# The experts of a routed layer on 240 slots instead of 256 where every expert fits

## The chip, the cores and the metric

The kernel runs on one core of a Trainium2 chip. Its time is that of one execution on the device, in microseconds; the one given is the median of three. The engines of the core are named PE (TensorE, matrix products), ACT (ScalarE), DVE (VectorE), POOL (GpSimd) and SP (SyncE, which here only starts transfers). They run their own programs and wait for each other through semaphores.

## What is computed

Three layers in a row over 1,536 tokens of width 384: a linear attention with decaying state, a dense layer, and a layer of eight experts, in which each token goes to the expert with the largest logit. Only the last matters here. Cut from the reference (`capacity` is 384):

```python
logits = x @ w_gate
expert_idx = np.argmax(logits, axis=1)
...
for i in range(N):
    e = expert_idx[i]
    if counts[e] < capacity:
        disp[e, counts[e]] = x[i]
        pos[i] = counts[e]
        counts[e] += 1
        keep[i] = True
h = np.maximum(np.einsum('ecd,edf->ecf', disp, w1), 0.0)
y = np.einsum('ecf,efd->ecd', h, w2)
...
out[i] = gate_w[i] * y[expert_idx[i], pos[i]]
```

`w1` is 384 x 1024 for each expert and `w2` is 1024 x 384.

## The kernel before

Attention, the dense layer and the routing come first (to about 325 us of the span). The routing writes every token's row with its gate weight and its number into a table in HBM, `dispatched`, 384 slots for each expert; the slots are filled from the first on. Then the experts run one after the other, as `expert(e, is_wide)` on every engine.

An expert has 384 slots, cut into three pieces of 128. `BASE` is two pieces, 256 slots. A count of the tokens of each expert, taken on the chip (`wide`, in the item "count"), says whether any has more than 256. If none has, all engines take a branch in which every expert works on the first two pieces only (`is_wide` is None); otherwise they take a wide branch, in which each expert's third piece hangs on its own flag. The stationary operand of a product is 128 columns, the moving one is what streams.

One expert in the narrow branch:

- **Up phase** (PE, `expert_up`, line 1302): for each of eight tiles f of the hidden width, 3 pieces of the input width times 3 products, so 72 matmuls. The factor 3 is there because each float32 number is held as a high and a low float32r part: high x high, high x low and low x high. The weights `w_hi`, `w_lo` are stationary, the slots `xe_hi`, `xe_lo` stream: 256 columns. ACT turns each tile into `hs_hi` by a relu out of the bank (`relu`, line 623), DVE writes `hs_lo` (`hidden_lo`, line 979).
- **Rows of the next expert** (`rows_in`): PE waits for the load `xs` and transposes two pieces (six transposes, line 1282), DVE copies them into `xe_hi` and `xe_lo` (lines 966, 968).
- **Down phase** (PE, `expert_down`, line 1315): for each of the two pieces 24 matmuls, now with the slots `hs` stationary (128 columns) and the weights streaming (384 columns). DVE scales the result into `yo`, which lies in `xa` (`scale`, line 990), and POOL scatters its rows to the output.
- **Weights of the next expert but one**: SP loads them as float32 into `stage0` (`w1`) and `stage1` (`w2`), 1,536 KB each. ACT writes the high part (line 618), DVE the low part (`split`, line 959), four pieces per matrix, between the other work: the splits of `w1` in the up phase, those of `w2` around the scales.

The order on each engine is that of the code. On SP the order of `load_expert` and the load of `xs` is:

```python
for e in range(E):
    if e:
        load_expert(e)
    if e >= 2:
        sp.wait_ge(s_yo, (e - 1) * SC)
...
    sp.dma_start(xs[:, e % 2], disp[e * CAP:(e + 1) * CAP, :]...
```

`load_expert` waits, through `s_lo`, for the fourth split (`w1`) and the eighth split (`w2`) of the expert before: the stage buffer must be empty. All these loads go through one queue, q1. `s_yo` counts the scales of the expert that used the buffer `xs` before.

Of the kernel before, what the change touches and what calls it, by code (L numbers as in the profile page):

```python
# [12 lines left out]
ALU = mybir.AluOpType  # L13
# [3 lines left out]
P = 128  # L17
# [9 lines left out]
DM = H * D  # L27
# [11 lines left out]
E = 8  # L39
# [4 lines left out]
SC = CAP // P  # L44
SB = 2
BASE = SB * P
ROW = DM + 2
FAR = float(1 << 20)
LEVELS = 7
# [132 lines left out]
def build(nc, f_in, qkk_in, v_in, w_in, w_out, w_out_t, w_gate, w1, w2, consts, out):  # L182
    ctx = ExitStack()
    with ctx:
# [35 lines left out]
        wide = sb("wide", [1, E + 1], I32)  # L220
        most = sb("most", [1, 1])
# [7 lines left out]
        yo = xa  # L229
# [273 lines left out]
        def _(act):  # L503
# [116 lines left out]
            def expert(e, is_wide):  # L620
                def relu(f, c0, c1):
                    act.wait_ge(*((s_eh, e * NF2 + f + 1) if f < NF2 else (s_eh3, (e - 1) * NF2 + f + 1)))
                    nc.scalar.activation(hs[0][:, f % NF2, c0:c1], up_bank[f % 4][:, 0:c1 - c0], ACT.Relu  # L623
                                         ).then_inc(s_er, 1)

                if e:
                    act.wait_ge(s_ey3, e)
                    act.wait_ge(s_ey, e * SB)
                for f in range(NF2):
                    relu(f, 0, BASE)  # L630
                    if f % 2 and e + 1 < E:
                        split(e + 1, f // 2)
                if e + 1 < E:
                    for i in range(4, 8):
                        split(e + 1, i)

                def last_slots():
                    for f in range(NF2, 2 * NF2):
                        relu(f, BASE, CAP)

                def no_last_slots():
                    act.wait_ge(s_er, (2 * e + 1) * NF2)
                    act.sem_inc(s_er, NF2)

                if is_wide is None:
                    no_last_slots()
                else:
                    with act.If(is_wide[e] != 0):
                        last_slots()
                    with act.Else():  # L650
                        no_last_slots()
# [73 lines left out]
        def _(dve):  # L725
# [250 lines left out]
            def hidden_lo(e, f, c0, c1):  # L976
                n = 2 * e * NF2 + f
                dve.wait_ge(s_er, n + 1)
                vec.scalar_tensor_tensor(hs[1][:, f % NF2, c0:c1], up_bank[f % 4][:, 0:c1 - c0], 0.0,
                                         hs[0][:, f % NF2, c0:c1].bitcast(FP32), ALU.max, ALU.subtract  # L980
                                         ).then_inc(s_hl if f < NF2 else s_hl3, 1)

            def expert(e, is_wide):

                def scale(c):
                    n = e * SC + c
                    dve.wait_ge(*((s_ey, e * SB + c + 1) if c < SB else (s_ey3, e + 1)))
                    if n >= 2:
                        dve.wait_ge(s_out[n % 2], 16 * (n // 2))
                    vec.tensor_scalar(yo[:, n % 2, 0:DM], [b5, b2][n % 2][:, 0:DM], xs[:, e % 2, c, DM:DM + 1],  # L990
                                      None, ALU.mult).then_inc(s_yo, 1)

                def ahead(i):
                    if e + 1 < E:
                        split(e + 1, i)

                if e == 0:
                    rows_in(0)
                if e:
                    dve.wait_ge(s_ey3, e)  # L1000
                    dve.wait_ge(s_ey, e * SB)
                for f in range(NF2):
                    hidden_lo(e, f, 0, BASE)
                    if f % 2:
                        ahead(f // 2)
                if e + 1 < E:
                    rows_in(e + 1)
                dve.wait_ge(s_xs[e % 2], 16 * (e // 2 + 1))
                if e >= 2:
                    for i in range(2):  # L1010
                        dve.wait_ge(s_out[i], 16 * ((e - 1) * SC // 2))
                vec.tensor_copy(tok[:, e % 2], xs[:, e % 2, :, DM + 1]).then_inc(s_tk, 1)
                for c in range(SB):
                    ahead(4 + 2 * c)
                    ahead(5 + 2 * c)
                    scale(c)
                def last_slots():
                    dve.wait_ge(s_te3, e + 1)
                    copy_slots(e, SB, b0, min(e + 2, E) * SB + e, s_xe3)
                    for f in range(NF2, 2 * NF2):  # L1020
                        hidden_lo(e, f, BASE, CAP)
                    scale(SB)

                def no_last_slots():
                    dve.wait_ge(s_yo, e * SC + SB)
                    dve.sem_inc(s_xh, 1)
                    dve.sem_inc(s_xe3, 1)
                    dve.sem_inc(s_hl3, NF2)
                    dve.sem_inc(s_yo, 1)

                if is_wide is None:
                    no_last_slots()
                else:
                    with dve.If(is_wide[e] != 0):
                        last_slots()
                    with dve.Else():
                        no_last_slots()

            def run(items, unsafe, base=0):
                for item in items:  # L1040
                    if item[0] == "gate":
                        gate(item[1])
                    elif item[0] == "flag":
                        find_flag(item[1])
                    elif item[0] == "mix":
                        mix(item[1])
                    elif item[0] == "grow" and not unsafe:
                        grow(item[1])
                    elif item[0] == "scores" and unsafe:
                        general(item[1], base)  # L1050
                    elif item[0] == "scores":
                        scores(item[1])
                    elif item[0] == "state":
                        state(item[1])
                    elif item[0] == "x":
                        x(item[1])
                    elif item[0] == "w_in":
                        split_in(item[1])
                    elif item[0] == "w_out":
                        split_out(item[1])  # L1060
                    elif item[0] == "up":
                        up(item[1])
                    elif item[0] == "gate_weights":
                        gate_weights()
                    elif item[0] == "x2_vec":
                        x2(item[1])
                    elif item[0] == "choice":
                        choice(item[1])
                    elif item[0] == "place":
                        place(item[1])  # L1070
                    elif item[0] == "count":
                        dve.wait_ge(s_cnt, 1)
                        vec.reduce_max(most[:], b4[0:1, CNT:CNT + E], axis=AX.X).then_inc(s_most, 1)
                        vec.tensor_scalar(wide[:, 0:E], b4[0:1, CNT:CNT + E], float(BASE), None, ALU.is_gt
                                          ).then_inc(s_wide, 1)
                        dve.wait_ge(s_most, 1)
                        vec.tensor_scalar(wide[:, E:E + 1], most[:], float(BASE), None, ALU.is_gt).then_inc(s_wide, 1)
                    elif item[0] in ("split", "lo"):
                        split(*item[1:])

# [24 lines left out]
        def _(pe):  # L1105
# [197 lines left out]
                                  xe[b][:, e % 2, kc, c0:c1], start=(kc == 0 and a == b), stop=(kc == KC - 1 and a == 1))  # L1303
                last.then_inc(s_eh if c0 == 0 else s_eh3, 1)

            def expert_down(e, c):
                n = e * SC + c
                if n >= 2:
                    pe.wait_ge(s_yo, n - 1)
                w = [x[:].rearrange("p (c n) -> p c n", c=NF2) for x in wts[e % 2][1]]  # L1310
                for f in range(NF2):
                    if c == 0:
                        pe.wait_ge(s_hl, e * NF2 + f + 1)
                    for a, b in parts:
                        last = mm([b5, b2][n % 2][:, 0:DM], hs[a][:, f, c * P:(c + 1) * P], w[b][:, f],  # L1315
                                  start=(f == 0 and a == b), stop=(f == NF2 - 1 and a == 1))
                last.then_inc(s_ey if c < SB else s_ey3, 1)

            def expert(e, is_wide):
# [2 lines left out]
                pe.wait_ge(s_lo, 8 * e + 4)  # L1322
                pe.wait_ge(s_xe, (e + 1) * SB)
                for f in range(NF2):
                    expert_up(e, f, 0, BASE)
                if e + 1 < E:
                    rows_in(e + 1)
                for c in range(SB):
                    if c == 0:
                        pe.wait_ge(s_lo, 8 * (e + 1))  # L1330
                    expert_down(e, c)
                def last_slots():
                    if e + 1 < E:
                        pe.wait_ge(s_xe, (e + 2) * SB)
# [142 lines left out]
```

## Time and profile before

| | |
|---|---|
| median of 3 runs | 486.23 us (485.64 to 486.88) |
| the profiled execution | 486.32 us, of which 484.5 us span |
| mean granted clock of PE | 0.961 of full speed |
| PE busy | 432.3 us, 89% of the span |
| DVE busy | 335.9 us, 69% |
| ACT busy | 244.6 us, 50% |

The span reaches from the first to the last instruction; what lies around it (1.8 us here) is start and end. Busy shares are those of the whole span, and matmuls overlap each other, so that a busy PE is not yet a PE at its peak. The chain of waits is followed back from the last instruction, at each step to what released it. A time to landing runs from the issue of a transfer to its completion.

### The profile page before, as it was taken

How to read it: one execution, taken by the hardware profiler on the slowest of the kernel's cores; microseconds unless marked ns; L12 is line 12 of the kernel's file. 1: busy time of each engine (PE TensorE's matmuls, PEld its weight loads, DVE VectorE, ACT ScalarE, POOL GpSimd, SP SyncE). 2: the span in 40 equal slices, each digit the busy share in tenths (PEclk: the TensorE clock that was granted, in tenths of full speed). 3: DMA queues.
4: the chain of work that ended last, by engine and by line, in shares of the span. 5: the costliest groups of instructions: out<-in, count | busy, mean ns of one | idle time of the engine just before them, and what ended most of it. 6: DMA issues, size and time to landing. Idle time of an engine off the chain costs nothing.

```text
span 484.5 us, 8937 instructions
## 1 busy us (share of the span) xinstructions
PE 432.3 (89%) x3440; PEld 403.7 (83%) x3440; DVE 335.9 (69%) x656; ACT 244.6 (50%) x484; POOL 136.3 (28%) x112
## 2 busy tenths in 40 slices
PE   2577799999999999999999999706999999999993
PEld 1355488999889999889999999606999999999993
DVE  1586779887886766876667887643867867877831
ACT  3182567766564546555465676511553553563420
POOL 0520212314314423125333474140023023113112
PEclk9797999999999999999999999955999999999998
DMA  8999663730023030200160010019367667568100
GB/s 289 411 351 391 225 191 117 271 93 2 18 76 110 35 93 1 86 9 35 37 241 0 3 49 1 1 61 350 120 215 251 217 207 257 204 197 287 50 31 31
DMA packets 31477, 68.00 MB, mean 140 GB/s; under 512 B 2612, under 2 KB 22092, under 8 KB 31040
## 3 DMA queue, kind: packets, MB, share of 16 engines
q1 hardware_dynamic: 24640, 53.09, 32.4%
q10 hardware_dynamic: 4480, 9.49, 5.1%
q0 software_dynamic: 2304, 4.74, 2.6%
q8 instruction: 31, 0.51, 0.4%
q14 instruction: 22, 0.18, 0.1%
HBM read 55.47 MB, written 14.19 MB: 144 GB/s over the span
## 4 chain that ended last, share of the span: by engine, by line
PE 80%; DMA 7%; DVE 5%; issue 4%; ACT 1%; POOL 1%; POOLq 0%; SPq 0%; ACTq 0%; DVEq 0%
PE acc L1270 21%; PE bank L1253 20%; PE bank L1315 7%; PE acc L1315 7%; DMA xs<-dispatched 6%; PE bank L1302 5%; PE bankA L1302 5%; PE bankA L1230 3%; PE bankA L1168 2%; PE bankA L1150 2%; PE bankA L1253 2%; PE bankA L1152 1%; PE acc L1282 1%; DMA nl<-in_f_logit 1%; PE bank L1204 1%
## 5 line engine op out<-in xcount | busy, mean ns | idle before, releaser
L479 POOL TENSOR_SCALAR mu<-mu 128x384 f32<-128x384 f32 x64 | 79.9, 1248 | 179.9 <-ACT mu L601 179.9
L869 DVE TENSOR_TENSOR g_raw<-mh,ml 128x384 f32<-128x384 f32 x64 | 36.0, 562 | 48.7 <-ACT ml L609 48.3
L1270 PE MATMUL acc<-w_out_hi,g_hi 128*128 128x392 f32 x192 | 65.7, 342 | 0.7 <-DVE g_lo L882 0.5
L959 DVE TENSOR_TENSOR w_lo<-stage,w_hi 128x768 fp32r<-128x768 f32 x64 | 59.7, 954 | 8.6 <-ACT w_hi L618 8.6
L1270 PE MATMUL acc<-w_out_hi,g_lo 128*128 128x392 f32 x192 | 65.2, 340 | 0.0
L1270 PE MATMUL acc<-w_out_lo,g_hi 128*128 128x392 f32 x192 | 65.2, 340 | 0.0
L1253 PE MATMUL bank<-xT_hi,w_in_hi 128*128 128x384 f32 x177 | 64.5, 365 | 0.6 <-issue 0.5
L498 POOL DMA_INDIRECT out<-xa,tok x24 | 28.6, 1190 | 128.4 <-DVE xa L990 112.5
L1253 PE MATMUL bank<-xT_lo,w_in_hi 128*128 128x384 f32 x177 | 59.5, 336 | 0.0
L1253 PE MATMUL bank<-xT_hi,w_in_lo 128*128 128x384 f32 x177 | 59.4, 336 | 0.0
L611 ACT ACTIVATE g_hi<-g_raw 128x384 fp32r<-128x384 f32 x64 | 33.6, 525 | 44.1 <-DVE g_raw L869 44.1
L601 ACT ACTIVATE mu<-bank 128x384 f32<-128x384 f32 x59 | 28.9, 490 | 50.0 <-PE bank L1253 50.0
L618 ACT ACTIVATE w_hi<-stage 128x768 fp32r<-128x768 f32 x64 | 50.3, 835 | 0.0
L623 ACT ACTIVATE hs_hi<-bank 128x256 fp32r<-128x256 f32 x32 | 12.3, 384 | 74.4 <-PE bank L1302 74.4
L1253 PEld LDWEIGHTS bank<-xT_hi,w_in_hi 128*128 128x128 f32 x177 | 33.2, 188 | 5.7 <-issue 2.1
L873 DVE SCALAR_TENSOR_TENSOR mu<-mu 128x384 f32<-128x384 f32 x64 | 35.4, 552 | 3.5 <-POOL mu L479 3.3
L1270 PEld LDWEIGHTS acc<-w_out_hi,g_hi 128*128 128x128 f32 x192 | 36.0, 188 | 1.6 <-DVE g_lo L882 1.0
L1270 PEld LDWEIGHTS acc<-w_out_hi,g_lo 128*128 128x128 f32 x192 | 36.0, 188 | 0.0
L1270 PEld LDWEIGHTS acc<-w_out_lo,g_hi 128*128 128x128 f32 x192 | 36.0, 188 | 0.0
L882 DVE TENSOR_TENSOR g_lo<-g_raw,g_hi 128x384 fp32r<-128x384 f32 x64 | 35.1, 549 | 0.6 <-ACT g_hi L611 0.6
L609 ACT ACTIVATE ml<-ml 128x384 f32<-128x384 f32 x64 | 33.6, 525 | 2.0
L878 DVE TENSOR_TENSOR mh<-bank,mu 128x384 f32<-128x384 f32 x59 | 32.9, 557 | 2.0
(164 smaller groups left out, 1045.1 us busy)
## 6 DMA issues: line engine op xcount, KB each, us to landing
stage<-in_moe_w SPq DMA_DIRECT2D x16, 1536.0 KB, 7.6
qkk<-in_qk SPq DMA_DIRECT2D x12, 704.0 KB, 5.3
dispatched<-far SPq DMA_DIRECT2D x4, 1158.0 KB, 10.8
xs<-dispatched SPq DMA_DIRECT2D x8, 579.0 KB, 7.6
vt<-in_v SPq DMA_DIRECT2D x12, 384.0 KB, 4.6
w_in_raw<-in_moe_w_in ACTq DMA_DIRECT2D x4, 768.0 KB, 9.3
w_turned<-in_moe_w_out_turned ACTq DMA_DIRECT2D x1, 3072.0 KB, 17.7
w_out_raw<-in_moe_w_out ACTq DMA_DIRECT2D x2, 1536.0 KB, 16.5
```

The costliest lines, as they stand in the source:

```text
L479: nc.gpsimd.tensor_scalar(mu[:, n % 2], mu[:, n % 2], E20, None, ALU.min).then_inc(s_um, 1)
L609: nc.scalar.activation(ml[:, n % 2], ml[:, n % 2], ACT.Exp, scale=-1.0).then_inc(s_mr, 1)
L611: nc.scalar.activation(gT[0][:, n % GR], g_raw[:, n % GR], ACT.Copy).then_inc(s_gh, 1)
L618: nc.scalar.activation(wts[e % 2][m][0][:, part], stage[m][:, part], ACT.Copy).then_inc(s_hi, 1)
L869: vec.tensor_tensor(g_raw[:, (n - 1) % GR], mh[:, (n - 1) % 2], ml[:, (n - 1) % 2], ALU.mult).then_inc(s_g, 1)
L873: vec.scalar_tensor_tensor(mu[:, n % 2], mu[:, n % 2], 2.0, mu[:, n % 2], ALU.add, ALU.mult).then_inc(s_n, 1)
L882: vec.tensor_tensor(gT[1][:, slot_], g_raw[:, slot_], gT[0][:, slot_].bitcast(FP32), ALU.subtract).then_inc(s_gl, 1)
L959: vec.tensor_tensor(lo[:, part], stage[m][:, part], hi[:, part].bitcast(FP32), ALU.subtract).then_inc(s_lo, 1)
L1253: last = mm(mlp_bank(n)[:, 0:GN], w[a][:, c, f * P:(f + 1) * P], xT[g % 2][b][:, c], start=(c == 0 and a == b), stop=(c == KC - 1 and a == 1))
L1270: last = mm(acc_bank[j][:, 0:WO], gT[a][:, n % GR, j * P:(j + 1) * P], w[b][:, f], start=(f == 0 and a == b), stop=(f == NF1 - 1 and a == 1))
L1302: last = mm(up_bank[f % 4][:, 0:c1 - c0], w[a][:, kc, (f % NF2) * P:(f % NF2 + 1) * P], xe[b][:, e % 2, kc, c0:c1], start=(kc == 0 and a = ...
L1315: last = mm([b5, b2][n % 2][:, 0:DM], hs[a][:, f, c * P:(c + 1) * P], w[b][:, f], start=(f == 0 and a == b), stop=(f == NF2 - 1 and a == 1))
```

## The change

A second size, `NARROW` = 240, is put beside `BASE`. The branch without a third piece is now taken if no expert has more than 240 tokens. In it, the up phase, the relu and the low part work on 240 columns, and the second piece of the down phase and its scale on 112 slots instead of 128. The wide branch keeps its code and its sizes and is now taken from 241 tokens on.

```diff
+NARROW = BASE - 16
...
-                    relu(f, 0, BASE)
+                    relu(f, 0, NARROW if is_wide is None else BASE)
...
-                    vec.tensor_scalar(yo[:, n % 2, 0:DM], [b5, b2][n % 2][:, 0:DM], xs[:, e % 2, c, DM:DM + 1],
+                    vec.tensor_scalar(yo[0:rows, n % 2, 0:DM], [b5, b2][n % 2][0:rows, 0:DM], xs[0:rows, e % 2, c, DM:DM + 1],
...
-                    hidden_lo(e, f, 0, BASE)
+                    hidden_lo(e, f, 0, NARROW if is_wide is None else BASE)
...
-                    scale(c)
+                    scale(c, min(P, (NARROW if is_wide is None else BASE) - c * P))
...
-                        vec.tensor_scalar(wide[:, E:E + 1], most[:], float(BASE), None, ALU.is_gt).then_inc(s_wide, 1)
+                        vec.tensor_scalar(wide[:, E:E + 1], most[:], float(NARROW), None, ALU.is_gt).then_inc(s_wide, 1)
...
-                        last = mm([b5, b2][n % 2][:, 0:DM], hs[a][:, f, c * P:(c + 1) * P], w[b][:, f],
+                        last = mm([b5, b2][n % 2][0:rows, 0:DM], hs[a][:, f, c * P:c * P + rows], w[b][:, f],
...
-                    expert_up(e, f, 0, BASE)
+                    expert_up(e, f, 0, NARROW if is_wide is None else BASE)
...
-                    expert_down(e, c)
+                    expert_down(e, c, min(P, (NARROW if is_wide is None else BASE) - c * P))
```

No instruction is added, removed or moved; only sizes change. On PE, at the end of the first expert's up phase, before stand these rows (`w_hi_96` and `w_lo_97` are the two parts of its `w1`, `xs` the next expert's rows, the last number the moving columns):

```order
L1302 MATMUL bankA<-xe_hi,w_hi_96 128x256
L1302 MATMUL bankA<-xe_lo,w_hi_96 128x256
L1302 MATMUL bankA<-xe_hi,w_lo_97 128x256
L1282 MATMUL acc<-cst,xs 128x128 x6
L1315 MATMUL bank<-w_hi_98,hs_hi 128x384
```

and after the change:

```order
L1304 MATMUL bankA<-xe_hi,w_hi_96 128x240
L1304 MATMUL bankA<-xe_lo,w_hi_96 128x240
L1304 MATMUL bankA<-xe_hi,w_lo_97 128x240
L1284 MATMUL acc<-cst,xs 128x128 x6
L1317 MATMUL bank<-w_hi_98,hs_hi 128x384
```

Only the width of the up matmuls differs; lines have moved by two. On DVE, from the end of the first expert's up phase to its second scale, before stand these rows (`stage_94` holds `w1`, `stage_95` holds `w2` of the next expert):

```order
L979 SCALAR_TENSOR_TENSOR hs_lo<-bankA,hs_hi 128x256 x2
L959 TENSOR_TENSOR w_lo_101<-stage_94,w_hi_100 128x768
L966 CAST xe_hi<-acc 128x3x128
L968 TENSOR_TENSOR xe_lo<-acc,xe_hi 128x3x128
L966 CAST xe_hi<-acc 128x3x128
L968 TENSOR_TENSOR xe_lo<-acc,xe_hi 128x3x128
L1012 CAST tok<-xs 128x3
L959 TENSOR_TENSOR w_lo_103<-stage_95,w_hi_102 128x768 x2
L990 TENSOR_SCALAR xa<-bank,xs 128x384
L959 TENSOR_TENSOR w_lo_103<-stage_95,w_hi_102 128x768 x2
L990 TENSOR_SCALAR xa<-acc,xs 128x384
```

and after the change:

```order
L981 SCALAR_TENSOR_TENSOR hs_lo<-bankA,hs_hi 128x240 x2
L961 TENSOR_TENSOR w_lo_101<-stage_94,w_hi_100 128x768
L968 CAST xe_hi<-acc 128x3x128
L970 TENSOR_TENSOR xe_lo<-acc,xe_hi 128x3x128
L968 CAST xe_hi<-acc 128x3x128
L970 TENSOR_TENSOR xe_lo<-acc,xe_hi 128x3x128
L1014 CAST tok<-xs 128x3
L961 TENSOR_TENSOR w_lo_103<-stage_95,w_hi_102 128x768 x2
L992 TENSOR_SCALAR xa<-bank,xs 128x384
L961 TENSOR_TENSOR w_lo_103<-stage_95,w_hi_102 128x768 x2
L992 TENSOR_SCALAR xa<-acc,xs 112x384
```

The order is the same; the first row is narrower and the last has fewer rows.

## Rows read from the trace of the kernel before

**Rows 1.** The page: span; busy us (share of the span) xinstructions; one costly group

```profile
span 484.5 us, 8937 instructions
...
PE 432.3 (89%) x3440; PEld 403.7 (83%) x3440; DVE 335.9 (69%) x656; ACT 244.6 (50%) x484; POOL 136.3 (28%) x112
...
L1270 PE MATMUL acc<-w_out_hi,g_hi 128*128 128x392 f32 x192 | 65.7, 342 | 0.7 <-DVE g_lo L882 0.5
```

**Rows 2.** Chain of waits, 350 us to the end: start us, us, what

```profile
353.75 7.89 DMA xs<-dispatched
361.69 0.88 PE acc L1282 x6
...
371.91 7.80 DMA xs<-dispatched
...
384.80 4.16 PE acc L1315 x24
388.96 2.15 PE bank L1302 x18
...
397.59 0.66 PE acc L1282 x6
...
406.59 2.15 PE bank L1302 x18
...
442.94 7.76 DMA xs<-dispatched
```

**Rows 3.** Timeline of PE, last up matmul of one expert: start us, us, instruction

```profile
397.31 0.28 PE L1302 MATMUL bankA<-xe_hi,w_lo 128*128 128x256 f32 x1
```

**Rows 4.** Timeline of PE in the last routing step, 314.8 to 315.5 us

```profile
315.08 0.38 PE L1399 MATMUL bank<-ohs,cst 128*128 128x24 f32 x2
315.31 0.38 PE L1403 MATMUL bank<-ohs,cst 128*128 128x8 f32 x2
```

**Rows 5.** Up matmuls in a stretch: us, PE busy (x), PEclk, DMA share, GB/s

```profile
332.60:337.60 5.00, 4.95 (x23) 0.50 1.06 375
```

**Rows 6.** Timeline of DVE, 360 to 370 us, idle time and releaser in brackets

```profile
362.54 0.96 DVE L959 TENSOR_TENSOR w_lo<-stage,w_hi 128x768 fp32r<-128x768 f32 x1 [0.31 <-ACT w_hi L618]
...
367.86 1.82 DVE L959 TENSOR_TENSOR w_lo<-stage,w_hi 128x768 fp32r<-128x768 f32 x2
```

**Rows 7.** Timeline of SP, 345 to 444 us; x2 is from first start to last end

```profile
345.93 6.55 SPq L412 DMA_DIRECT2D stage<-in_moe_w  x2
...
363.52 6.55 SPq L412 DMA_DIRECT2D stage<-in_moe_w  x2
...
381.68 6.55 SPq L412 DMA_DIRECT2D stage<-in_moe_w  x2
389.98 0.37 SPq L456 DMA_DIRECT2D xs<-dispatched  x1
399.76 6.55 SPq L412 DMA_DIRECT2D stage<-in_moe_w  x2
407.61 0.37 SPq L456 DMA_DIRECT2D xs<-dispatched  x1
417.38 6.55 SPq L412 DMA_DIRECT2D stage<-in_moe_w  x2
425.30 0.37 SPq L456 DMA_DIRECT2D xs<-dispatched  x1
435.08 6.55 SPq L412 DMA_DIRECT2D stage<-in_moe_w  x2
```

**Rows 8.** Landing of issues at 389.98, then 407.61 and 425.30: KB each, us

```profile
xs<-dispatched SPq DMA_DIRECT2D x1, 579.0 KB, 7.1
...
xs<-dispatched SPq DMA_DIRECT2D x1, 579.0 KB, 7.4
```

**Rows 9.** Timeline of PE near 47 us, plain float32 matmul in two passes

```profile
47.54 0.91 PE L1152 MATMUL bankA<-nl,cst 128*128 128x384 f32 x2
```

More of the change, by code:

```diff
@@ L983, in expert, with scale @@
             def expert(e, is_wide):
-                def scale(c):
+                def scale(c, rows=P):
                     n = e * SC + c
@@ L1304, in expert_up, with expert_down @@
                 last.then_inc(s_eh if c0 == 0 else s_eh3, 1)
-            def expert_down(e, c):
+            def expert_down(e, c, rows=P):
                 n = e * SC + c
```

## The prediction

> **What bounds the kernel now.** I read the page first. The span is 484.5 us, and the tensor engine is busy 89% of it [rows 1]. All that the change touches lies in the last third, where the eight experts run, so the chain of waits of that stretch comes next [rows 2]. Where nothing disturbs it, an expert's period is tensor work alone: four pieces of 18 matmuls of 256 columns (the up phase), six transposes, and two pieces of 24 matmuls of 384 columns (the down phase). From 388.96 to 406.59 that is 17.63 us, the 17.65 on which I build below. In three experts the chain leaves the tensor engine and goes through a load of rows instead: the transfer `xs<-dispatched` issued at 353.75, 371.91 and 442.94 lands after 7.89, 7.80 and 7.76 us, and only then can the transposes start. So this stage has two bounds close together, tensor work and the arrival of the next expert's rows, and in three of the six experts that wait for such a load the second one already wins by a few tenths.
>
> A matmul's own duration (0.28 us for 256 columns [rows 3]) is a latency and overlaps its neighbours; what it costs is the distance between two starts. The chain gives that: 18 in 2.15 to 2.16 us is 120 ns for 256 columns, 24 in 4.16 is 173.3 ns for 384 [rows 2]. The difference, 53.3 ns for 128 columns, is 0.417 ns per column, one column per cycle at 2.4 GHz, and 13.3 ns are left over in both.
>
> **What the change does, part by part.** The seeded inputs, routed as the reference does, put 200, 210, 208, 167, 133, 192, 234 and 192 tokens on the eight experts. The largest is 234, so the narrow branch is taken after the change as before it, now with 240 slots.
>
> *The up phase.* 72 matmuls per expert, 576 in all, stream 240 columns instead of 256. No row shows a float32r matmul below 256 columns, so I bound it. By the line through the two known widths it is 100 + 13.3 = 113.3 ns, 6.7 less. The other end is no gain: each matmul also loads 128 columns of weights, and if that load took the whole 120 ns, a shorter stream would save nothing. What speaks to it are the matmuls with only 24 and 8 moving columns behind a weight load of the same 128 columns [rows 4]. Two starts 0.23 us apart (315.08, 315.31) enclose two passes, 115 ns each, although almost nothing is streamed. That is the load's own pace, with float32 operands. So the bounds are 113 and 120 ns, and I take 113.3, as the load row lies nearer to it and the 13.3 ns appear as well at 384 columns, where the load has 50 ns to spare. The saving is 72 x 6.7 = 0.48 us per expert.
>
> The Trainium skill ("TensorE: Matmul & The Clock Gate", section "LDWEIGHTS (loading the stationary operand)") puts a load of P columns at P/1.2 ns, an estimate of 106.7 ns for 128 columns, as long as 256 columns stream; by that rule with the same 13.3 ns on top, 240 columns would stay at 120 ns and the sum would be zero. The 115 ns of the row lie between.
>
> In the first expert 24 of the 72 matmuls run at the half clock (granted 0.50, 23 of them in 5.00 us, so about 213 ns each [rows 5]), where the load of weights is stretched too; I give them between 0 and 13 ns each and take the middle, 0.16 us. With 48 x 6.7 = 0.32 the first expert saves 0.48 as well.
>
> *The down phase.* The second half of the slots becomes 112 stationary columns instead of 128. The moving side stays 384 columns wide, 173.3 ns, far above the load of the weights, so these 192 matmuls gain nothing. Likewise the scale that writes 112 rows: its length is set by 384 elements per row. The transposes and copies of rows into `xe` stay at 256.
>
> *The other engines.* The relu on ScalarE and the low part on VectorE lose 16 of their 256 elements. In the up phase VectorE waits 0.31 us per pair of tiles for ScalarE, as before the split at 362.54 [rows 6], and both can follow a period of 2.04 us for a pair instead of 2.16. Nothing to gain, and they have room.
>
> *What comes into the way: the load of rows.* The load for the next expert is last in a fixed string: after the up phase's end U, VectorE finishes its fourth split, does four copies, the tokens, two splits, a scale and two more splits (362.54 to 369.68 [rows 6]); the last split releases the load of the second weight matrix. In the row of the sync engine two issues are merged, so the second one starts at 345.93 + 6.55 - 0.37 = 352.11 in the first such row, 369.71 in the next, 405.94 in the fourth [rows 7]. The last up matmul of that expert starts at 397.31, so U is 397.43 [rows 3], and the issue is at U + 8.51. The rows' load stands behind this weight load on the same queue and lands, counted from the weight load's issue, after 361.64 - 352.11 = 9.53 us; the other five by the same sum 10.01, 9.22, 9.07, 9.14 and 9.44 [rows 2, 7, 8]. Call this number A. It hangs on U, not on the tensor engine's down phase, and the shorter matmuls don't touch it.
>
> Let w be an expert's wait ahead of its transposes. From U to the next U the tensor engine needs 17.65 us + w. The rows are used 0.05 us after they land (361.64 and 361.69 [rows 2]). The next wait is then w' = 8.51 + A + 0.05 - 17.65 - w = A - 9.09 - w, or nothing; the first expert has none. Check with before: 0.44, 0.48, 0, 0, 0.05, 0.30, sum 1.27 us, and the three waits of size fall on the very experts in which the chain goes through the load. With 0.48 us less tensor work it is w' = A - 8.61 - w: 0.92, 0.48, 0.13, 0.33, 0.20, 0.63, sum 2.69 us. So of the 6 x 0.48 = 2.88 us that these six experts save, 1.42 go back into waiting for rows.
>
> **The sum.** First expert 0.48, whose rows are loaded long before; six experts 2.88 - 1.42 = 1.46; the last, which loads nothing, 0.48: 2.42 us. The profiled execution took 486.32 us, so 483.9 us; the median of the three shown is 486.23, practically the same.
>
> **The rivals.**
>
> *The weight load holds the pace.* 240 columns cost about what 256 did, 118 to 120 ns. Then nothing, or up to 0.5 us, comes off: 485.8 to 486.3. For it: the 256-column spacing is very rigid, and the 115 ns of the load row lie just under 120. Against it: the same 13.3 ns at 384 columns. The rule of the skill cited above gives this outcome. Chance 0.3.
>
> *The narrower matmul falls out of its fast form (the other side).* Its place is the up phase. The rows know two other prices for 4-byte columns: the transposes, 128 columns in 110 ns (0.66 us for six [rows 2]), 0.86 ns per column, and plain float32, two passes of 384 columns within 0.91 us [rows 9], so at most 2.4 ns per column. If float32r's 0.417 ns per column holds only for wide streams and the limit lies at 256, 240 columns cost 206 ns by the first price (86 more, 576 times, 50 us: about 535 us with all waits for rows gone) or up to 570 ns by the second (450 more, 259 us: up to about 744 us). The widths that the trace has at the fast price are 256, 384 and 392 [rows 1, 2], so it excludes nothing here, and nothing in it hints at such an edge. It decides from a spacing of 123 ns up. Chance 0.13, with 0.02 for smaller losses.
>
> *The load of rows moves along.* If A shrinks because the queue's earlier transfers are finished sooner, the waits stay at 1.3 us and 6 x 0.48 + 0.96 = 3.8 us come off: 482.5. Against it: the string ahead of the issue is VectorE work of fixed length, and the load shares its queue with 1536 KB of weights. If instead the arrival were tied to the end of the down phase, only about 0.3 of the six would be left, total 1.3 us: 485.0. Together chance 0.15, the forecast itself 0.4.
>
> **The numbers.** 0.3% of this kernel, about what a measurement can tell from no change, is 1.46 us: faster below 484.8, slower above 487.7. Faster holds the forecast and most of the moving load: 0.50. Same holds the weight-load rival, the late arrival and some of the forecast's lower end: 0.35. Slower is the lost fast form: 0.15. The range of 482.3 to 486.8 takes in both bounds of the matmul and of A and leaves out only the slow case.
>
> **What would show it.** Starts of up matmuls 113 ns apart (18 in 2.04 us) confirm the first step; 120 means the load, 200 or more the lost form. The transposes of all six middle experts should wait for `xs<-dispatched`, and the issue of the second weight load should still stand at U + 8.5. Periods of 17.2 us in the middle would mean that the rows came earlier than I say. Down matmuls should stay at 173.3 ns. The forecast is wrong above all if the spacing isn't 113 ns.

## The result, and the profile after

The changed kernel takes 482.67 us (median of 13 runs, 480.71 to 484.29), the kernel before 486.23 us in the same comparison (median of 13, 483.74 to 487.62). The ratio is 0.994, with a 95% interval of 0.9925 to 0.9955: 2.2 to 3.6 us less. The profiled execution took 482.74 us, of which 480.9 us span.

The page's first lines: span, and busy us (share of the span) xinstructions.

```profile
span 480.9 us, 8937 instructions
...
PE 428.2 (89%) x3440; PEld 399.6 (83%) x3440; DVE 334.7 (70%) x656; ACT 242.6 (50%) x484; POOL 136.0 (28%) x112
```

The shares stay as in [rows 1]; the difference is to be found in the chain. The chain of waits of the expert stage after the change (start us, us, what):

```profile
352.88 7.77 DMA xs<-dispatched
360.69 0.87 PE acc L1284 x6
...
370.95 7.53 DMA xs<-dispatched
...
383.59 4.16 PE acc L1317 x24
387.75 2.03 PE bank L1304 x18
...
395.83 0.85 PE acc L1284 x6
...
406.02 7.16 DMA xs<-dispatched
...
423.49 7.17 DMA xs<-dispatched
...
440.93 7.37 DMA xs<-dispatched
...
474.02 0.63 DVE xa L992
```

Against [rows 2], 18 up matmuls take 2.03 us instead of 2.15 (112 ns each, 120 before), 24 down matmuls 4.16 us as before. And the chain now goes through the load of the rows in five experts instead of three. How the wait of one of them looks on PE (timeline, idle time and releaser in brackets):

```profile
359.66 0.28 PE L1304 MATMUL bankA<-xe_hi,w_lo 128*128 128x240 f32 x1
360.69 0.55 PE L1284 MATMUL acc<-cst,xs 128*128 128x128 f32 x3 [0.76 <-DMA xs<-dispatched]
```

The last up matmul's successor could start 0.11 us after it, at 359.77 (0.12 us after it with 256 columns); the transposes start at 360.69, so this wait is 0.92 us. Read that way from the unrounded starts in the two traces, the waits of the second to the seventh expert were 0.49, 0.41, 0, 0.02, 0 and 0.36 us before, together 1.28, and are 0.93, 0.68, 0.14, 0.32, 0.33 and 0.52 now, together 2.92. The view of waits tells the same in its own measure. Weight loads of the transposes before the change (who waited for what: us in total, times, longest):

```profile
PEld acc L1282 <- DMA xs<-dispatched: 1.4, 3, 0.5
```

and after it:

```profile
PEld acc L1284 <- DMA xs<-dispatched: 3.1, 6, 1.0
```

Three waits have become six, and their sum has grown by 1.7 us. The issues of weight loads after the change, on the sync engine (x2 from the first start to the last end), answer to [rows 7]:

```profile
345.03 6.55 SPq L414 DMA_DIRECT2D stage<-in_moe_w  x2
352.88 0.37 SPq L458 DMA_DIRECT2D xs<-dispatched  x1
362.09 6.55 SPq L414 DMA_DIRECT2D stage<-in_moe_w  x2
```

The second weight load is issued at 345.03 + 6.55 - 0.37 = 351.21, the rows land at 360.65, so the prediction's A is 9.44 here. The other five are 10.21, 9.43, 9.01, 9.24 and 9.42: as before within 0.2 us.

The time by stage, from the starts of the up phases in the two traces (before, the first, second and last up phase start at 332.65, 352.57 and 459.79 us, and the last down matmul at 476.57; after, at 332.14, 351.69, 457.41 and 473.64):

| | before | after | difference | predicted |
|---|---|---|---|---|
| first expert | 19.92 | 19.56 | -0.36 | -0.48 |
| second to seventh expert | 107.22 | 105.72 | -1.50 | -1.46 |
| last expert, to its last matmul | 16.78 | 16.23 | -0.55 | -0.48 |
| all | | | -2.41 | -2.42 |

The two profiled executions differ by 3.58 us, 1.17 more than that. 0.52 of it lies ahead of the experts (their first transposes start at 328.84 instead of 329.36) and 0.66 behind the last matmul (7.29 us from its start to the end of the span instead of 7.95). Neither belongs to the change: in the experiments below the first transposes of kernels with 256 columns start at 328.3, 328.6 and 331.4 us, of those with 240 at 328.4 to 328.9, and the stretch behind the last matmul is 7.3 or 7.9 to 8.2 us with either width.

### The profile page after: what moved, and what is told of

Its sections match the earlier page's. It is cut to its first block, busy times and chain, and to the rows that moved or that the text cites. A ratio compares the mean times of both kernels' runs of the same rounds, so it can differ in the third digit from the quotient of the medians.

```text
span 480.9 us, 8937 instructions
## 1 busy us (share of the span) xinstructions
PE 428.2 (89%) x3440; PEld 399.6 (83%) x3440; DVE 334.7 (70%) x656; ACT 242.6 (50%) x484; POOL 136.0 (28%) x112
## 3 DMA queue, kind: packets, MB, share of 16 engines
q10 hardware_dynamic: 4480, 9.49, 5.2%
## 4 chain that ended last, share of the span: by engine, by line
PE 76%; DMA 10%; DVE 5%; issue 4%; ACT 1%; POOL 1%; POOLq 0%; SPq 0%; ACTq 0%; DVEq 0%
PE acc L1272 21%; PE bank L1255 20%; DMA xs<-dispatched 8%; PE bank L1317 7%; PE acc L1317 7%; PE bankA L1232 3%; PE bank L1304 3%; PE bankA L1304 3%; PE bankA L1170 2%; PE bankA L1152 2%; PE bankA L1255 2%; PE acc L1284 1%; PE bankA L1154 1%; DMA nl<-in_f_logit 1%; PE bank L1206 1%
## 5 line engine op out<-in xcount | busy, mean ns | idle before, releaser
L625 ACT ACTIVATE hs_hi<-bank 128x240 fp32r<-128x240 f32 x32 | 11.9, 372 | 75.0 <-PE bank L1304 75.0
```

## The experiments

**Half of the change: only the up phase.**

```diff
-                    expert_down(e, c, min(P, (NARROW if is_wide is None else BASE) - c * P))
+                    expert_down(e, c)
```

The same for `scale`, and the second piece reads `c * (P - 16)` to that plus `P`.

> Half of the change alone: 240 columns in the up phase, relu and low part; the down phase and its scale keep 128 stationary slots in both pieces. To keep all slots it reads within the 240 that exist, the second piece takes slots 112 to 239, so the second half of each expert's output rows goes to the wrong tokens. Theory (all the gain is the narrower stream of the up matmuls): the same time as the changed kernel, 482.7 us within 0.7, up matmuls 112 ns apart, down matmuls 173.3 ns. Rival (the 112-slot piece of the down phase carries part of the gain): 0.5 to 1.5 us slower than the changed kernel.

Measured: 482.37 us, ratio to the kernel before 0.9937 (0.9912 to 0.9962), that of the whole change. Up matmuls are 112 ns apart. From its chain of waits, and its waits for the rows:

```profile
386.82 2.03 PE bank L1304 x18
```

```profile
PEld acc L1284 <- DMA xs<-dispatched: 3.4, 4, 1.0
```

No part of the gain is seen to come from the 112-slot piece.

**The other half: only the down phase.**

```diff
-                    expert_up(e, f, 0, NARROW if is_wide is None else BASE)
+                    expert_up(e, f, 0, BASE)
```

The same for `relu` and `hidden_lo`.

> The other half alone: 256 columns in the up phase, 112 stationary slots in the second piece of the down phase and 112 rows in its scale. Theory: the time of the kernel before, 486.2 us within 0.7, ratio 1.000; down matmuls with 112 stationary columns still 173.3 ns apart. Rival: ratio 0.997 or less, because fewer weight columns are loaded or the scale and scatter are cheaper.

Measured: 485.60 us, ratio 1.0011 (0.9995 to 1.0027). The loads of the weights do become shorter. Instructions of the down phase's line in this kernel (duration ns min/median/max, first and last start, forms):

```profile
L1317 PEld LDWEIGHTS bank<-w_hi,hs_hi x64: 173/182/191, 343.3 to 474.8; 128*128 128x128 f32 x32, 128*112 128x112 f32 x32
L1317 PE MATMUL bank<-w_hi,hs_hi x64: 334/336/418, 343.3 to 474.9; 128*128 128x384 f32 x32, 128*112 128x384 f32 x32
```

The lowest load is 173 ns (187 with 128 columns), the matmuls' 334 ns stay, and their starts stay 173 to 174 ns apart. It is hidden work that became shorter. The two halves together settle that the up phase makes all of the gain, within their intervals.

**A narrower up phase: 192 columns.**

```diff
-NARROW = BASE - 16
+NARROW = BASE - 64
```

The branch's threshold stays at 240, so this kernel leaves out the tokens above an expert's 192nd.

> 192 columns in the up phase and 64 slots in the second piece, the branch still taken up to 240 tokens. It leaves out the tokens above the 192nd of an expert. Theory (below 256 columns the spacing is set by the load of 128 weight columns): up matmuls stay 107 to 112 ns apart and the time stays that of the changed kernel, 482.0 to 483.0 us. Rival (one column per cycle plus 13.3 ns goes on): 93.3 ns apart, up phase 6.7 us instead of 8.1; the waits for rows then grow to about 1.1 us per expert and the time is about 477 us. Second rival (a slower form of the matmul below some width): 165 ns or more apart, over 505 us.

Measured: 482.56 us, ratio 0.9932 (0.9907 to 0.9957), nothing beyond the change although another 48 columns were cut. From its chain of waits:

```profile
421.83 1.99 PE bank L1304 x18
423.82 2.01 PE bankA L1304 x18
```

That is 111 ns each; the line through 256 and 384 columns would say 93. So below some width the stream no longer counts. No slower form appears at 240 or at 192 columns either.

**Less to load: 96 of 128 weight columns.** Three kernels, at 192, 240 and 256 columns, each with this edit (a quarter of the hidden tile isn't computed):

```diff
-                        last = mm(up_bank[f % 4][:, 0:c1 - c0], w[a][:, kc, (f % NF2) * P:(f % NF2 + 1) * P],
+                        last = mm(up_bank[f % 4][0:96, 0:c1 - c0], w[a][:, kc, (f % NF2) * P:(f % NF2) * P + 96],
```

> 192 columns streamed as in the run with that width, and only 96 of the 128 weight columns loaded in each up matmul, so a quarter of each hidden tile is left stale. Theory (with 128 weight columns the load holds the pace at 110 to 112 ns): the spacing falls, to 93 ns if the stream with its 13.3 ns on top takes over, or to about 85 ns if the load still holds. Rival (a fixed pace of about 111 ns for every matmul of this kind, whatever is loaded or streamed): it stays 110 to 112 ns.

> The changed kernel (240 columns streamed) with only 96 of the 128 weight columns loaded in each up matmul, a quarter of each hidden tile left stale. Now the stream is the longer part. Theory (at 240 columns the 112 ns were the load of 128 weight columns, 107 ns and a few on top, and the 13.3 ns of the wide matmuls belong to the stream): 113 ns, as the line through 256 and 384 columns says. Rival (the few ns on top depend on how close load and stream are, and a stream with room beside it runs at its 100 ns and little more): 102 to 109 ns. In the half clock 200 ns, that is 240 columns at 1.2 GHz, in place of 213.

> The kernel before (256 columns streamed) with only 96 of the 128 weight columns loaded in each up matmul. Theory (stream and 13.3 ns): 120 ns as before. Rival (part of the 120 ns came from the weight load, which was as long as the stream): 109 to 116 ns.

Chain of waits with 192 columns and 96 loaded, then 240 and 96, then 256 and 96:

```profile
453.82 1.61 PE bank L1304 x18
```

```profile
406.45 1.98 PE bankA L1304 x18
```

```profile
425.10 2.09 PE bank L1302 x18
```

Together with the earlier rows, the distance between two up matmuls at the full clock:

| columns streamed (one per cycle) | 128 weight columns loaded | 96 loaded |
|---|---|---|
| 256 (106.7 ns) | 120 ns | 116 ns |
| 240 (100 ns) | 112 ns | 110 ns |
| 192 (80 ns) | 111 to 112 ns | 89.5 ns |

At 192 columns the load is the pace: a quarter less of it takes 22 ns away, so the rival of a fixed pace is out. At 240 columns the same cut takes 2 ns, at 256 4 ns. So at 240 and 256 columns both count a little, and what lies on top of the stream is not a constant: 13.3 ns at 256, 12 at 240, and 10 and 9 with the shorter load. Nearness of load and stream doesn't explain it either: at 384 columns the load has 53 ns to spare and the 13.3 ns are there as well. The first expert shows the load without anything on top, at the half clock. Up matmuls after the change, and with 96 columns loaded (timeline of PE):

```profile
333.11 0.41 PE L1304 MATMUL bank<-xe_lo,w_hi 128*128 128x240 f32 x1
333.32 0.41 PE L1304 MATMUL bank<-xe_hi,w_lo 128*128 128x240 f32 x1
```

```profile
333.02 0.40 PE L1304 MATMUL bank<-xe_lo,w_hi 128*96 128x240 f32 x1
333.22 0.40 PE L1304 MATMUL bank<-xe_hi,w_lo 128*96 128x240 f32 x1
```

With 128 loaded it is 213 ns, as with 256 columns streamed before; with 96 loaded 200 ns, which is 240 columns at 1.2 GHz. The three kernels took 477.36, 481.57 and 486.49 us, in one execution each. The first has 9.5 us of waits for rows in its trace, three times those of the changed kernel: the faster the tensor engine, the more it waits for them.

**The rows in two loads.**

```diff
-                sp.dma_start(xs[:, e % 2], disp[e * CAP:(e + 1) * CAP, :].rearrange("(c p) n -> p c n", p=P)
-                             ).then_inc(s_xs[e % 2], 16)
+                for c0, c1, done in ((0, SB, s_xs), (SB, SC, s_xt3)):
+                    rows = disp[e * CAP + c0 * P:e * CAP + c1 * P, :].rearrange("(c p) n -> p c n", p=P)
+                    sp.dma_start(xs[:, e % 2, c0:c1], rows).then_inc(done[e % 2], 16)
```

VectorE, ahead of its copy of the row numbers (`tok`), and the wide branch's third piece wait for the second load through `s_xt3` as well.

> The changed kernel with the load of an expert's rows cut in two: first the 256 slots that the transposes wait for (386 KB), then the last 128 with a semaphore of their own. Theory (the rows arrive at the end of a string of transfers in one queue, so they come earlier by the time of the 193 KB that no longer stand before them, 0.5 to 0.7 us): waits ahead of the transposes fall from 2.9 us to about 1.3 us in total, time about 481.1 us, ratio to the kernel before 0.990. Rival (the arrival is a fixed latency after the issue of the load, 7.2 to 7.8 us whatever its size): no change from the changed kernel, 482.7 us.

Measured: 481.82 us, ratio 0.9917 (0.9897 to 0.9937). Landing times of its loads from 350 to 445 us (KB each, median us to landing), and its waits:

```profile
xs<-dispatched SPq DMA_DIRECT2D x6, 386.0 KB, 7.2
xs<-dispatched SPq DMA_DIRECT2D x6, 193.0 KB, 7.3
```

```profile
PEld acc L1287 <- DMA xs<-dispatched: 2.0, 4, 0.8
```

The waits read from the starts fell from 2.92 to 2.00 us, and the second to seventh experts took 104.79 us, 0.93 less than after the change. The direction is the theory's, the size only some 60% of the 1.6 us expected, and the ratio's interval overlaps that of the changed kernel (0.9925 to 0.9955), so the time alone does not show the gain. The medians from issue to landing, 7.2 us here and 7.3 for the whole load in the changed kernel, say little about the bytes, because the rows are issued at a varying time (1.7 to 2.7 us after the change) behind the weights. Counted from the issue of the second weight load, the first part lands after 8.96, 9.40, 8.71, 8.82, 8.99 and 9.49 us, 0.40 less on average than the whole did (9.46), where 0.5 to 0.7 had been expected. A third of the bytes is worth 0.4 us, so all of them are worth about 1.2 (an estimate, three times that): a small part of the 7 us.

**The rows ahead of the second weight matrix.**

```diff
                 if e:
-                    load_expert(e)
+                    load_expert(e, (0, 1) if e < 2 else (0,))
                 if e >= 2:
...
                              ).then_inc(s_xs[e % 2], 16)
+                if e >= 2:
+                    load_expert(e, (1,))
```

The number in the brackets picks the matrix.

> The changed kernel, in which the sync engine issues the load of an expert's rows ahead of the load of its second weight matrix instead of behind it (from the third expert on; everything else as it was). Theory (the rows are late because they stand behind 1536 KB of weights in one queue): they land about 4 us after their issue at the down phase's end + 1.2, so within the 8.1 us of the up phase; all waits ahead of the transposes vanish (2.9 us in the changed kernel) and the second weights, now about 1.1 us later, are still in time: about 479.8 us, ratio to the kernel before 0.987. Rival (the rows wait for something else, or the later weights now hold up the splits and the down phase): 482 us or more, with waits of VectorE or PE on the weight splits.

> The same reordering of the two loads in the kernel before, with 256 columns everywhere. Theory: its waits for rows were only 1.3 us, so it gains about that: 484.9 us, ratio 0.997, and between this kernel and the changed one with the same reordering lie the whole 8 x 0.57 = 4.5 us of the shorter up phases, less the half clock's part, against 2.4 us between the last two kernels' expert stages as they were. Rival (the waits are no price of the order): the distance between the two reordered kernels stays about 2.5 to 3 us.

Measured: with 240 columns 479.20 us, ratio 0.9868 (0.9845 to 0.9891); with 256 columns 484.04 us, ratio 0.9976 (0.9956 to 0.9996). In the kernel with 240 columns the six loads of rows land 4.0 us after their issue (median):

```profile
xs<-dispatched SPq DMA_DIRECT2D x6, 579.0 KB, 4.0
```

No wait for rows is left, and the chain of an expert is tensor work from end to end:

```profile
385.96 2.03 PE bank L1307 x18
387.99 2.02 PE bankA L1307 x18
390.00 2.02 PE bank L1307 x18
392.02 2.02 PE bankA L1307 x18
394.04 0.65 PE acc L1287 x6
394.69 4.17 PE acc L1320 x24
398.86 4.16 PE bank L1320 x24
403.03 2.03 PE bank L1307 x18
```

The period is 17.07 us. In the same order with 256 columns it is 17.63 (386.09 to 403.72):

```profile
386.09 2.15 PE bank L1305 x18
...
403.72 2.15 PE bank L1305 x18
```

The second weights are now issued 10.6 us after the end of the up phase instead of 8.5, so 2.1 us later and not the 1.1 expected. ScalarE waits for them ahead of its splits:

```profile
ACT w_hi L623 <- DMA stage<-in_moe_w: 2.7, 5, 1.0
```

but nothing behind it reaches the tensor engine. The second to seventh experts take 102.37 us with 240 columns and 105.70 with 256: 3.33 us between them, which is 6 x 0.555. With the old order of the loads the same change of width gave 1.50 us there. Most of the other 1.8 us had gone into waiting for rows (2.92 us instead of 1.28). The medians of the two reordered kernels lie 4.84 us apart, the ratios 0.0108 (5.2 us), with intervals of about 1 us on either side; the 4.5 us expected lie within. Their two profiled executions lie only 2.1 us apart, as the one with 240 columns took 0.6 us longer ahead of the experts, 0.35 in the first expert, where more of its matmuls fell into the half clock (22 distances of 213 ns against 14), and 0.9 behind the last matmul. The experiment removes the waits by the order in one queue; whether a queue of their own would bring the rows as early was not tried. The kernel with 240 columns and the rows first is the fastest of all.

## Why the prediction was right, and where it was off

*The place of the gain.* Right: the up phase alone, shown by the two halves (0.9937 and 1.0011).

*The spacing of 240-column matmuls.* 113.3 ns predicted, 112 measured (8.07 us for 72 instead of 8.16). The number holds, its reason only in part. The prediction carried 13.3 ns on top of the stream down to 240 columns and held the load to be the lesser bound. The load of 128 weight columns in fact sets 111 to 112 ns at 192 columns, and the stream of 240 columns takes 110 ns beside a load of 96: at 240 the two bounds are level within 2 ns, and by there cutting columns has all but ceased to pay. The step of the prediction that failed is "I take 113.3, as ... the 13.3 ns appear as well at 384 columns, where the load has 50 ns to spare": what lies on top depends on the load beside it (13.3 and 9 ns at 256 columns with 128 and 96 loaded). [Rows 4] had the load's pace nearly right, 115 ns against 111 to 112.

*The load rule.* At the half clock, the distance with 128 loaded columns is 213 ns whether 256, 240 or 192 stream, 1.67 ns per loaded column. At the full clock that would be 106.7 ns, and 111 to 112 are measured at 192 columns, so 5 ns lie on top where the load is the pace. The Trainium skill's rule ("TensorE: Matmul & The Clock Gate", section "LDWEIGHTS (loading the stationary operand)") gives an estimate of 106.7 ns for 128 columns. At the full clock the traces agree with that to 5 ns; at the granted clock of 0.50 they show 213 ns, twice as much, and there the measurement decides. The rival made of it, 118 to 120 ns, fell because it added 13.3 ns to the load as well.

*The first expert at the half clock.* Half wrong: its 24 slow matmuls gained nothing (213 ns before and after) where 0.16 us had been given to them. The stage lost 0.36 us instead of 0.48. That it can be compared at all is chance: both traces have 23 such slow distances, the traces of the experiments with 128 columns loaded 14 to 22, and the first expert took 19.1 to 19.9 us with 256 columns and 19.0 to 19.6 with 240.

*The wait for rows.* Right in mechanism, and near in size. Predicted waits after the change were 0.92, 0.48, 0.13, 0.33, 0.20 and 0.63 us, sum 2.69; measured 0.93, 0.68, 0.14, 0.32, 0.33 and 0.52, sum 2.92. With the true up phase (8.07 us) and the A of this execution, w' = A - 8.52 - w gives 0.92, 0.77, 0.14, 0.35, 0.37 and 0.53. The run with the up phase alone is the harder test, as its waits alternate: with its own A (9.21, 10.08, 9.31, 9.32, 9.13, 9.44) the formula gives 0.69, 0.87, 0, 0.80, 0 and 0.92 us, and 0.67, 0.81, 0, 0.81, 0 and 0.94 were measured. That the arrival hangs on the queue order is shown by the reordering, which removed every wait; that the wait takes back part of the gain is shown by 1.50 against 3.33 us. The prediction expected all six experts to wait; in the trace of the changed kernel they do, in that of the up phase alone only four do.

*The sum.* 2.42 us predicted, 2.41 us found in the expert stage, 2.2 to 3.6 us by the comparison of runs. That the first two agree to 0.01 us is luck. The saving of six up phases was put too low (2.88 us predicted, 3.33 measured) and so was what goes back into waiting (1.42 predicted, 1.64 measured); another 0.2 us went into slightly longer transposes and down phases, a few hundredths in each expert. The waits also differ from one execution to the next: the two runs of the half changes have the same two widths in the up phase, and their second to seventh experts took 106.75 and 105.93 us, 0.82 apart and not 1.50. The 0.5 and 0.7 us more in the single profile lie outside the stage.

*The rivals.* The lost fast form did not occur (the spacing stays at 112 ns or less down to 192 columns). A load of rows that moves along did not occur (A 9.4 to 9.5 us on average in both traces). Nor does the arrival hang on the end of the down phase, behind which the rows themselves are issued: between the trace of the changed kernel and that of the up phase alone A differs by at most 0.3 us in any expert, the time from the rows' own issue to their landing by up to 0.6 (7.17 and 6.57 us in the sixth).

## What to carry to other kernels

In these runs a float32r matmul with a fresh stationary operand cost the longer of its stream and its weight load, and at the full clock 5 to 13 ns more, for which they give no rule. Before cutting streamed columns, ask how far down the load lets them count; here the gain all but ends at 240 of 256 (112 ns, and 111 to 112 at 192), and only a smaller load beside them brought the 192 columns lower (89.5 ns, in a kernel that leaves out a quarter of each hidden tile). So the next step would be fewer loads, which no run here tries. When a stage has two bounds within a few per cent, write the recurrence of the wait between them: it told the waits of six experts to about 0.2 us each, and it pointed to an edit that on top of the change gave at least as much again (a ratio of 0.9868 after 0.994): an urgent 579 KB load had stood behind 1,536 KB that could wait.

## What the runs showed of the hardware that was not expected

Behind 1,536 KB on the same queue, the 579 KB of rows took 7.0 to 7.8 us from issue to landing, ahead of them 4.0. Cutting them to 386 KB brought their landing only 0.4 us forward: the place in the queue was most of the price, not the bytes.

The time on top of a float32r stream at the full clock is no constant of the instruction: 13.3 ns at 256 columns with 128 weight columns loaded, 9 with 96, 12 and 10 at 240, and 13.3 again at 384 with 128. Where 192 columns stream and the load of 128 is the longer part, 5 ns lie on top of the load; with 192 streamed and 96 loaded, both 80 ns, 9.5. At the half clock nothing lies on top, and the distance is the longer of stream and load to the nanosecond (213 or 200 ns, and 160 with 192 streamed and 96 loaded). Why the full clock adds these ns stays open.
